# Search steps of an expert loop moved by half a step or a step, and two copies moved from VectorE to ScalarE

## The diff under test

Of the search: on VectorE `slots` and the two `one_hot` steps and `token_ids` come one step (one value of f) later. On TensorE the fifth `spread` moves from between the gate and the value product of f = 0 into the middle of the value product; the sixth `count` from the end of f = 0 to between gate and value product of f = 1; the sixth `spread` from there to the end of f = 1's products; `ranks` and `compact` half a step or a step later. Of the tail: the copies of `x2_hi` and `x2_lo` to the upper partitions go from VectorE to ScalarE, with a semaphore of their own; VectorE does `tail_sum` in step j = 1 as before, but the tail's low part, and the low part of the first 128 columns, in step j = 2.

```diff
--- before.py
+++ after.py
@@ -704,6 +704,7 @@
     xt_done, x_hi_ready, x_lo_ready = sem("xt2_done"), sem("x_hi_ready"), sem("x_lo_ready")
     h_done, h_hi_ready, h_lo_ready = sem("h_done"), sem("h_hi_ready"), sem("h_lo_ready")
     tail_moved, tail_summed, tail_low = sem("tail_moved"), sem("tail_summed"), sem("tail_low")
+    tail_ready = sem("tail_ready")
     f2_done, x2_hi_ready, x2_lo_ready = sem("f2_done"), sem("x2_hi_ready"), sem("x2_lo_ready")
     g_done, v_done, sig_ready, prod_ready = sem("g_done"), sem("v_done"), sem("sig_ready"), sem("prod_ready")
     tile_done = sem("tile_done")
@@ -1058,16 +1059,10 @@
             dve.tensor_tensor(ps[0][0:TAIL, 0:CAP], ps[0][0:TAIL, 0:CAP], prod[0:TAIL, 0, :], ALU.add).then_inc(tail_summed, 1)
 
         def x2_part(p, q):
-            if q == 0:
-                tail_sum(p)
             dve.wait_ge(x2_hi_ready, 3 * p + q + 1)
             if q == 0:
-
-                dve.tensor_copy(x2_hi[TAIL:P, 2, :], x2_hi[0:TAIL, 2, :].bitcast(F32))
                 dve.tensor_tensor(x2_lo[0:TAIL, 2, :], ps[0][0:TAIL, 0:CAP], x2_hi[0:TAIL, 2, :].bitcast(F32),
                                   ALU.subtract).then_inc(tail_low, 1)
-                dve.wait_ge(tail_low, p + 1)
-                dve.tensor_copy(x2_lo[TAIL:P, 2, :], x2_lo[0:TAIL, 2, :].bitcast(F32)).then_inc(x2_lo_ready, 1)
             else:
                 dve.tensor_tensor(x2_lo[:, q - 1, :], ps[q][:, 0:CAP], x2_hi[:, q - 1, :].bitcast(F32),
                                   ALU.subtract).then_inc(x2_lo_ready, 1)
@@ -1101,12 +1096,12 @@
                         thresholds(r, n)
                     if n == NPASS:
                         members(r) if more is True else remaining(r)
-                    if n == NPASS + 1:
+                    if n == NPASS + 2:
                         slots(r)
-                    if n in (NPASS + 2, NPASS + 3):
+                    if n in (NPASS + 3, NPASS + 4):
                         for part in range(HOT // 2):
-                            one_hot(r, (n - NPASS - 2) * HOT // 2 + part)
-                    if n == NPASS + 4:
+                            one_hot(r, (n - NPASS - 3) * HOT // 2 + part)
+                    if n == NPASS + 5:
                         token_ids(r)
                     if more is True and n in (NPASS + 6, NPASS + 7):
                         choose_all(r + 1, n - NPASS - 6)
@@ -1122,8 +1117,11 @@
                     split_lo(dve, p, n_expert - 1)
             for j in range(3):
                 early(n)
-                if j > 0:
-                    x2_part(p, j - 1)
+                if j == 1:
+                    tail_sum(p)
+                if j == 2:
+                    x2_part(p, 0)
+                    x2_part(p, 1)
                 late(n)
                 n += 1
             x2_part(p, 2)
@@ -1204,6 +1202,13 @@
                 act.wait_ge(f2_done, 3 * p + q + 1)
                 act.activation(x2_hi[:, q - 1, :], ps[q][:, 0:CAP], ACT.Copy).then_inc(x2_hi_ready, 1)
 
+        def tail_twice(p):
+
+            act.wait_ge(x2_hi_ready, 3 * p + 1)
+            act.activation(x2_hi[TAIL:P, 2, :], x2_hi[0:TAIL, 2, :].bitcast(F32), ACT.Copy)
+            act.wait_ge(tail_low, p + 1)
+            act.activation(x2_lo[TAIL:P, 2, :], x2_lo[0:TAIL, 2, :].bitcast(F32), ACT.Copy).then_inc(tail_ready, 1)
+
         def sigmoid(p, f):
             s = f % 2
             act.wait_ge(g_done, M2 * p + f + 1)
@@ -1244,8 +1249,10 @@
                 if isinstance(p, int) and p == 0 and m == 3:
                     weights(p, n_expert - 1)
             keep_ids(p)
-            for j in range(3):
-                x2_part(p, j)
+            x2_part(p, 0)
+            x2_part(p, 1)
+            tail_twice(p)
+            x2_part(p, 2)
             for f in range(M2):
                 sigmoid(p, f)
                 product_part(p, f)
@@ -1354,12 +1361,14 @@
                 ins = pe.transpose(x_bank(p, a)[:, t * P:(t + 1) * P], xg[:, t, a * P:(a + 1) * P], ident[:, :])
             ins.then_inc(xt_done, 1)
 
-        def blocks(out_ap, parts, cols, hi, lo, last_ready=None, order=(0, 1, 2)):
+        def blocks(out_ap, parts, cols, hi, lo, last_ready=None, order=(0, 1, 2), halfway=None):
 
             passes, waited = [], last_ready is None
             for a in order:
                 passes += [(4, hi, 2), (4, lo, 2)] if a == 2 else [(2 * a, hi, a), (2 * a, lo, a), (2 * a + 1, hi, a)]
             for k, (w, x, a) in enumerate(passes):
+                if k == len(passes) // 2 and halfway is not None:
+                    halfway()
                 if a == order[2] and not waited:
                     pe.wait_ge(*last_ready)
                     waited = True
@@ -1412,15 +1421,16 @@
             if k1 == M1:
                 ins.then_inc(f2_done, 1)
 
-        def gate_or_value(p, f, g):
+        def gate_or_value(p, f, g, halfway=None):
             s = f % 2
             if f == 0 and g == 0:
-                pe.wait_ge(x2_lo_ready, 3 * p + 2)
+                pe.wait_ge(x2_lo_ready, 2 * p + 1)
+                pe.wait_ge(tail_ready, p + 1)
                 pe.wait_ge(h_lo_ready, M1 * p + M1)
             if f >= 2:
                 pe.wait_ge((sig_ready, p_lo_ready)[g], M2 * p + f - 1)
             blocks(ps[2 * s + g][:, 0:CAP], lambda w, c: Wgv[:, g, w, c], slice(f * P, (f + 1) * P), x2_hi, x2_lo,
-                   (x2_lo_ready, 3 * p + 3) if f == 0 and g == 0 else None, (0, 2, 1)).then_inc((g_done, v_done)[g], 1)
+                   (x2_lo_ready, 2 * p + 2) if f == 0 and g == 0 else None, (0, 2, 1), halfway).then_inc((g_done, v_done)[g], 1)
 
         def rows_out(p, f):
             s = f % SLOTS
@@ -1453,18 +1463,12 @@
             r = p + 1
 
             def mid(n):
-                if more:
-                    if more is True and 0 < n <= NPASS:
-                        spread(r, n - 1)
-                    if n == NPASS + 1:
-                        ranks(r)
+                if more is True and n > 0:
+                    spread(r, n - 1)
 
             def end(n):
-                if more:
-                    if more is True and n < NPASS:
-                        count(r, n)
-                    if n == NPASS + 3:
-                        compact(r)
+                if more is True:
+                    count(r, n)
 
             n = 0
             for m in range(2, M1):
@@ -1486,12 +1490,18 @@
                 n += 1
             for f in range(M2):
                 gate_or_value(p, f, 0)
-                mid(n)
-                gate_or_value(p, f, 1)
+                if more is True and f == 1:
+                    count(r, NPASS - 1)
+
+                gate_or_value(p, f, 1, (lambda: spread(r, NPASS - 2)) if more is True and f == 0 else None)
                 if f >= 2:
                     rows_out(p, f - 2)
-                end(n)
-                n += 1
+                if more is True and f == 1:
+                    spread(r, NPASS - 1)
+                if more and f == 2:
+                    ranks(r)
+                if more and f == 5:
+                    compact(r)
                 if more and f in (8, 9, 10):
                     turn_x(r, f - 8)
             if not more:
```

## The computation

```python
# mixture: x (3072, 320), w1 (8, 320, 1024), w2 (8, 1024, 320)
logits = x @ w_gate
order = np.argsort(-logits.flatten())
for idx in order:                       # greedy, at most cap = 384 tokens each
    tok, e = idx // E, idx % E
    if assigned[tok] >= 0 or counts[e] >= cap: continue
    assigned[tok] = e; counts[e] += 1
for e in range(E):
    h = np.maximum(x[assigned == e] @ w1[e], 0.0)
    out[assigned == e] = h @ w2[e]
# shared layer: w_gate, w_val (320, 1536), w_out (1536, 320)
gate = 1.0 / (1.0 + np.exp(-(out @ w_gate)))
y = gate * (out @ w_val) @ w_out
```

## Baseline

| | |
|---|---|
| median of 3 runs | 851.45 us (851.18 to 851.89) |
| profiled execution, its own time | 852.19 us |
| its span in the profile | 850.3 us |
| TensorE matmul busy | 804.5 us, 95% |
| VectorE busy | 543.1 us, 64% |
| ScalarE busy | 294.6 us, 35% |
| GpSimd busy | 124.5 us, 15% |
| chain that ended last | TensorE 81%, VectorE 9% of the span |
| granted TensorE clock, mean | 0.978 |
| from 400 to 480 us (one expert) | TensorE busy 79.35 us of 80, VectorE 50.77 us, clock 1.00 |

### Its profile

One profiled execution on the slowest core, in us unless ns is written; L12 is line 12 of the kernel. 1 busy time (PEld: TensorE's weight loads), 2 busy tenths in 40 slices (PEclk: granted clock), 3 DMA queues, 4 the chain that ended last, 5 costly groups with the idle time before them and its releaser, 6 DMA issues.

```text
span 850.3 us, 17703 instructions
## 1 busy us (share of the span) xinstructions
PE 804.5 (95%) x6511; PEld 764.7 (90%) x6511; DVE 543.1 (64%) x1410; ACT 294.6 (35%) x554; POOL 124.5 (15%) x154
## 2 busy tenths in 40 slices
PE   6999999954899999999999999999999999999996
PEld 3899998942789999998999899989999999999996
DVE  7888888878767656746764676567656743753321
ACT  5555545422323421441253134213421442343222
POOL 3323334334001010100011010101010100101001
PEclk9999999965999999999999999999999999999999
DMA  7787878334204101300130023003101300320000
GB/s 134 153 172 151 170 151 175 82 103 131 82 7 120 39 25 50 101 15 23 49 114 24 0 68 96 23 6 119 39 23 49 99 15 24 92 74 24 1 1 24
DMA packets 126883, 60.54 MB, mean 71 GB/s; under 512 B 106544, under 2 KB 120112, under 8 KB 126832
## 3 DMA queue, kind: packets, MB, share of 16 engines
q1 hardware_dynamic: 124144, 51.21, 25.1%
q0 software_dynamic: 2688, 8.65, 2.9%
HBM read 50.80 MB, written 9.04 MB: 70 GB/s over the span
## 4 chain that ended last, share of the span: by engine, by line
PE 81%; DVE 9%; issue 2%; DMA 1%; ACT 1%; SPq 1%; POOL 0%; POOLq 0%; DVEq 0%; ACTq 0%
PE ps L1366 41%; PE psOut L1433 14%; PE ps L1410 8%; PE psR L1325 4%; PE psI L491 3%; PE psS L480 2%; PE psJ L497 2%; PE psT L462 1%; PE psX L522 1%; DVE prob L284 1%; PE psR L1354 1%; DVE shared L929 1%; PE psE L472 1%; DVE C L301 1%; DVE neg L307 1%
## 5 line engine op out<-in xcount | busy, mean ns | idle before, releaser
L1366 PE MATMUL ps<-x_hi,Wgv 128*128 128x384 f32 x960 | 280.6, 342 | 0.7 <-DVE x_lo L1072 0.7
L1366 PE MATMUL ps<-x_lo,Wgv 128*128 128x384 f32 x576 | 193.6, 336 | 0.0
L1366 PEld LDWEIGHTS ps<-x_hi,Wgv 128*128 128x128 f32 x960 | 176.6, 188 | 1.3 <-DVE x_lo L1072 1.3
L1433 PE MATMUL psOut<-Wo,h_hi 128*128 128x320 f32 x564 | 125.2, 308 | 0.0
L1222 ACT ACTIVATE h_hi<-ps 128x384 fp32r<-128x384 f32 x96 | 47.2, 492 | 184.1 <-DVE ps L1079 184.1
L1366 PEld LDWEIGHTS ps<-x_lo,Wgv 128*128 128x128 f32 x576 | 108.3, 188 | 0.0
L1433 PEld LDWEIGHTS psOut<-Wo,h_hi 128*128 128x128 f32 x564 | 96.9, 188 | 0.0
L1410 PE MATMUL ps<-h_hi,W 128*128 128x384 f32 x320 | 93.9, 346 | 0.0
L1079 DVE TENSOR_TENSOR ps<-results,ps 128x384 f32<-128x384 f32 x96 | 54.0, 562 | 52.9 <-PE ps L1366 49.7
L1433 PE MATMUL psOut<-Wo,h_lo 128*128 128x320 f32 x282 | 87.1, 309 | 0.0
L1366 PE MATMUL ps<-x_hi,W 128*128 128x384 f32 x310 | 85.3, 339 | 0.0
(11 more groups left out here) (218 smaller groups left out, 1294.4 us busy)
## 6 DMA issues: line engine op xcount, KB each, us to landing
raw<-in_moe_w_dram SPq DMA_DIRECT2D x15, 512.0 KB, 4.3
raw<-in_moe_w_dram SPq DMA_DIRECT2D x16, 480.0 KB, 3.8
raw<-in_moe_w_dram SPq DMA_DIRECT2D x16, 256.0 KB, 3.8
q_raw<-in_q_dram SPq DMA_DIRECT2D x24, 160.0 KB, 2.7
k_raw<-in_k_dram SPq DMA_DIRECT2D x24, 160.0 KB, 3.3
v_aug<-in_v_dram SPq DMA_DIRECT2D x24, 160.0 KB, 3.5
o_raw<-in_o_gate_dram SPq DMA_DIRECT2D x24, 160.0 KB, 3.6
x_dram<-x_sb SPq DMA_DIRECT2D x24, 160.0 KB, 2.5
```

The source lines that it names most:

```text
L1366: ins = pe.matmul(out_ap, parts(w, cols), x[:, a, :], start=(k == 0), stop=(k == len(passes) - 1))
L1433: ins = pe.matmul(psOut[t][:, 0:DM], x[:, PS + s, cols], Wo[:, f, w, :], start=(f == 0 and n == 0), stop=(f == M2 - 1 and n == 2))
```

## Timing with the edit

The edit saved 0.84% of the run time.

| | before | after |
|---|---|---|
| median | 851.32 us (849.76 to 851.89, 6 runs) | 844.04 us (842.62 to 844.95, 6 runs) |
| profiled execution | 852.19 us, span 850.3 us | 844.14 us, span 842.4 us |
| ratio | | 0.9916, 95% interval 0.9903 to 0.9928 |
| TensorE matmul busy | 804.5 us | 802.8 us |
| VectorE busy | 543.1 us | 534.8 us |

The kernel is 7.3 us faster.

A forecast was written before the change was run, and what follows sets the result against it. TensorE was taken to bound the kernel in the expert loop, waiting for the fourth pass's count: 6 x 0.92 = 5.5 us, less a little, so 851.45 - 5.2 = 846.25 us; predicted 846.2 us, between 845.0 and 848.6.

The forecast's parts named there:

- What bounded the stage: Expert loop: TensorE bounds; it waits most for the fourth search pass's count, on VectorE's threshold tests, six times, 3.8 us.
- The size of that term: Fourth count, fed in time: saves 0.61 + 0.15 + 0.16 = 0.92 us per expert, 5.5 us over six.
- imperfect fits: A little taken off the 5.5 us sum, leaving 5.2 us to subtract from 851.45 us.
- Room for the moved work: ScalarE and VectorE were said to have room for the moved copies; no time was given for it.
- keep their matmuls and only run later: TensorE's last count, spread, ranks and compaction: same matmuls, only later; no term in the sum.
- The feared loss: Delayed VectorE work makes TensorE wait 1 us or more per expert, about 852 us; slower had chance 0.02.
- about 1 us: Later products in the expert loop: estimated to stay ahead of their readers by this much.
- The row numbers: Expected some 4 us later in the expert loop, still ahead of the transposes.

## Afterwards

### Why the prediction was right about the cause and too high by 2 us

- **What bounded the stage: right.** The forecast said that what TensorE waited for most in the expert loop was the count of the fourth search pass, for threshold tests that VectorE made too late because it first finished the tail of the `w2` product. In the kernel before, the count waited 0.61 us and lasted 0.92 us; after the change there is no wait and it lasts 0.77 us. With only the tail's steps moved and the search left alone the kernel took 844.67 us, and with only the search moved 850.60 us, against 851.33 us. The main cause of the gain is that VectorE no longer puts the tail's two copies and low part ahead of the descent that TensorE's next count hangs on: the tail's steps alone make the loop 5.68 us shorter, of 6.70 us. Of these steps the two copies matter most: with the low part put back ahead of the descent and the copies left on ScalarE, the loop lost only 0.50 us again.
- **The size of that term: nearly right.** The forecast took 0.92 us for each of six experts, 5.5 us. Measured were 0.95 us an expert (the way from the count to the next spread became 0.18 us shorter, where 0.15 was reckoned), and 5.68 us over the loop with the tail part alone. The 0.3 us taken off "for imperfect fits" was not lost.
- **Room for the moved work: right.** ScalarE idles 2.68 us after the copies. VectorE waits 0.56 us for the next spread after both low parts. What the forecast did not see is that ScalarE was not needed: with the copies back on VectorE, but behind the next count, the kernel took 844.33 us and the period of an expert was the same 78.62 us.
- **The step that failed: that the last count, spread, ranks and compaction "keep their matmuls and only run later", counted as zero.** The sum gave the moved search steps no term, and they bring 0.13 us in most of the seven experts that have a next one. With only the search moved, an expert's period fell from 79.70 to 79.57 us and the loop by 0.87 us in its profile. Of the 0.13 us, 0.11 us is in the stretch where TensorE transposes the next expert's tokens in three groups: from the first group to the third 8.95 us before, 8.84 us after and with the search part alone, and 8.95 us with the tail part alone. The forecast looked for losses there and for no gain. The medians are too coarse to show this term (850.60 us with the search part alone, a ratio of 0.9997 whose interval includes 1); the loop in the profiles shows it. With it and without the 0.3 us taken off, the loop alone brings the time to 851.32 - 6.70 = 844.6 us, already below the range's lower end of 845.0 us.
- **The scatter ahead of the loop was left out of the range.** Six profiles, of the kernel before, the changed one and four variants with the same work ahead of the loop, show the loop's first count between 220.86 and 223.79 us. The loop itself accounts for 6.70 us of the change's gain; the medians differ by 7.28 us. The other 0.6 us is within that scatter and within the ratio's interval (6.1 to 8.3 us), so it is not shown to be the change's. The tail part alone shows the same: its loop gained 5.68 us, its median 6.7 us, to 844.67 us. A lower bound of 845.0 us, 1.2 us under the point, had no room for both this and an overlooked term.
- **The feared loss did not come.** Later products and one-hot blocks could have made TensorE wait a microsecond per expert. The product of f = 1 did come late: ScalarE waited up to 4.8 us for it, 3.3 us at most before. TensorE shows no such wait. In one expert the low part of that product ends 0.67 us before TensorE starts the value product of f = 3, which writes over its input (412.56 against 413.23), and 2.1 us before TensorE reads it; the forecast had estimated about 1 us. The row numbers were about as late as forecast: the gather of the next tokens starts 9.9 us ahead of the first transposes, where it had been 14.3 us.

Open is what makes the stretch of the transposes faster when the search runs later. TensorE shows no wait in it in either kernel. The same fp32 matmuls follow one another some 0.176 us apart before and 0.174 us after, at a granted clock of 1.00 in both, while in the gate and value products just ahead of the stretch and behind it they are 0.173 to 0.174 us apart in both. Other traffic does not tell the two apart: VectorE is busy 2.63 and 2.39 us in the two halves of the stretch before, 2.63 and 2.38 us after, and the DMA share is 0.21 and 0.00 in both. The fifth and sixth passes' later counts and spreads are not needed for it, since the seventh expert, with no search pass beside it, gains 0.12 us (73.95 to 73.83 us from its first gate product to the next expert's). Which of the other moved steps does it was not tried.

The way to the cause is the one that the Trainium skill gives ("Perfetto Trace Analysis", Optimization Strategy): take the engine one optimizes for, find its gaps and what they wait for, and make that dependency start sooner. The trace agrees: a gap of 0.61 us (0.73 in the first expert), in six experts, was worth 5.7 us. The Trainium skill's "Trainium Kernel Development and Optimization" (Performance Expectations) calls matmul busy time a bad metric for closeness to roofline. It was a poor one for the gain too: it fell only from 804.5 to 802.8 us while the span fell by 7.9 us, at 95% in both.

### What to carry to other kernels

Where several engines run a side computation in lockstep beside a saturated one, look on the helper engine for work that nobody needs yet and that stands ahead of a step the saturated engine will wait for; moving it one place back can be enough, and moving it to another engine need not bring more. Here the loop became 6.51 us shorter with the tail's steps merely behind the next count on VectorE, 6.20 us with only the copies moved to ScalarE, and 6.70 us with both, each time with the later search steps. Count the saving over the whole stretch in which the waiting instruction stands (here from one spread over the count to the next spread), with the stretched duration of the waiting instruction and the lost overlap, and not from the wait alone: here the wait of 0.61 us stood for 0.95 us. A range for a change of 0.6% needs room for the scatter of the stages that the change doesn't touch.

### What the runs showed of the hardware that was not expected

A group of 24 small matmuls whose second half waits for its input shows as a longer group (0.92 us with the late tests, 0.81 us with tests a little late, 0.77 us undisturbed), without any further idle time printed beside it. In the trace its thirteenth matmul starts 0.17 us after the twelfth with the late tests and 0.05 us with tests a little late, where the others follow by 0.025 us. And the same matmuls, on a TensorE that does not wait, took 8.95 us or 8.84 us for the same stretch depending on where other small steps stood, the last of TensorE's own some 12 us earlier. The four kernels with the later search steps show 8.84 us in all seven experts, but for 8.90 us once in each of two of them; the two without show 8.95 us in six experts and 8.89 us in the seventh.
